# The products up by sevens begin in groups 2 and 3 of the first layer's last round, with ScalarE applying the gate there

## The diff under test

The last two groups of round 2 (four pairs of chunks) are computed by `period`, by sevens, and two plain groups remain ahead of them. The preparation of the first pair and of that round's token sums moves to the plain steps 1 to 7 of round 2; round 3 makes its token sums in the way rounds 4 and 5 do. Since these four pairs belong to layer 1, their `square` must carry the gate: ScalarE squares in place in `relu` and applies `s*x + b` in a second operation, with a semaphore between the two. The queue that loads layer 2's weights waits for the new readers of the old weights.

```diff
+    SEVENS = L2 - 1
+    LAST_PLAIN = 2
+    EARLY = (NG - LAST_PLAIN) * 2
...
         def rounds_left(eng, step, period):
-            for g in range(1, NG):
-                group(step, L2 - 1, g)
+            for g in range(1, LAST_PLAIN):
+                group(step, SEVENS, g)
+            for g in range(LAST_PLAIN, NG):
+                for q in range(2):
+                    period(SEVENS, g, q)
...
         def is_opening(u, g, q):
-            return u == L2 and is_first(g) and q == 0
+            return u == SEVENS and isinstance(g, int) and g == LAST_PLAIN and q == 0
+        def starts(u, g, q):
+            return is_opening(u, g, q) or u > SEVENS and is_first(g) and q == 0
         def pair_of(u, g, q):
-            return PAIRS * (u - L2) + 2 * g + q
+            return PAIRS * (u - L2) + 2 * g + q + EARLY
...
         def preparation(u, g, j):
-            return 4 * (g - 1) + j if u == L2 - 1 and isinstance(g, int) and g else None
+            return 4 * g + j if u == SEVENS and isinstance(g, int) and 4 * g + j else None
+        LAST_PREPARED = 4 * LAST_PLAIN - 1
...
+            with sp.Fori(0, LAST_PLAIN) as g:
                 for j in range(4):
-                    sp.wait_ge(win_lo_done, 4 * g + ((L2 - 1) * STEPS + j + 1))
-                    sp.wait_ge(wout_lo_done, 4 * g + ((L2 - 1) * STEPS + j + 1))
+                    sp.wait_ge(win_lo_done, 4 * g + (SEVENS * STEPS + j + 1))
+                    sp.wait_ge(wout_lo_done, 4 * g + (SEVENS * STEPS + j + 1))
+                    load_weights(1, g, j)
+            for g in range(LAST_PLAIN, NG):
+                for j in range(4):
+                    t = pair_of(SEVENS, g, j // 2)
+                    sp.wait_ge(w_sums_done, 4 * t + 4)
+                    sp.wait_ge(wp_lo_done, 3 * t + 3)
+                    sp.wait_ge(wout_lo_done, 4 * g + (SEVENS * STEPS + j + 1))
                     load_weights(1, g, j)
 
...
-                        made = 4 * (u - L2) + SUM_ORDER.index(x) + 1
+                        made = 4 * (u - SEVENS) + SUM_ORDER.index(x) + 1
                         pe.wait_ge(t_hi_done, made)
                         pe.wait_ge(t_lo_done, made)
                     if isinstance(t, int) and t == 0:
-                        pe.wait_ge(relu_done, STEPS * L2)
+                        pe.wait_ge(relu_done, SEVENS * STEPS + 4 * LAST_PLAIN)
                     elif i == 0:
...
-                products(u, pair_of(u, g, q), q, is_first(g) and q == 0)
+                products(u, pair_of(u, g, q), q, starts(u, g, q))
...
             def prepare(step_number):
-                if step_number in (4, 5):
+                first = 4 * LAST_PLAIN
+                if step_number == 1:
+                    cast_first_row(first, 0)
+                elif step_number == 2:
+                    cast_sums(0, 0)
+                    cast_last(first, 0)
+                elif step_number in (6, 7):
                     act.wait_ge(t_sums_done, 2 * KC)
-                    for x in SUM_ORDER[2 * (step_number - 4):2 * (step_number - 3)]:
-                        cast_sum(L2, x)
-                elif step_number == 8:
-                    act.wait_ge(w_loaded[0], 16 * (NG + 1))
-                    cast_first_row(0, 0)
-                elif step_number == 9:
-                    cast_sums(0, 0)
-                    act.wait_ge(w_loaded[1], 16 * (NG + 1))
-                    cast_last(0, 0)
+                    for x in SUM_ORDER[2 * (step_number - 6):2 * (step_number - 5)]:
+                        cast_sum(SEVENS, x)
...
+            def squares(u, s, c):
                 wait(act, square_done, s)
                 nc.scalar.activation(relu[:], h_sums[:, 2 * c:2 * c + 2].rearrange("p a n -> p (a n)"), ACT.Relu
                                      ).then_inc(relu_done, 1)
                 act.wait_ge(relu_done, s + 1)
                 act.wait_ge(g_lo_done, s - 1)
-                nc.scalar.activation(square[:, c], relu[:], ACT.Square).then_inc(square_done, 1)
+                if u >= L2:
+                    nc.scalar.activation(square[:, c], relu[:], ACT.Square).then_inc(square_done, 1)
+                    return
+                nc.scalar.activation(relu[:], relu[:], ACT.Square).then_inc(gate_link, 1)
+                act.wait_ge(gate_link, s - first_gated + 1)
+                nc.scalar.activation(square[:, c], relu[:], ACT.Identity, bias=gate[:, 1:2], scale=gate[:, 0:1]
+                                     ).then_inc(square_done, 1)
+            first_gated = SEVENS * STEPS + 4 * LAST_PLAIN
...
-                if u > L2 and is_first(g) and q == 0:
-                    act.wait_ge(t_sums_done, 2 * KC * (u - L2 + 1))
+                if u > SEVENS and is_first(g) and q == 0:
+                    act.wait_ge(t_sums_done, 2 * KC * (u - SEVENS + 1))
                     act.wait_ge(m_done, 7 * t)
                     for x in SUM_ORDER:
                         cast_sum(u, x)
                 nc.scalar.copy(h_sums[:, M1], PRODUCTS[0][2]).then_inc(m1_copied, 1)
                 wait_weights(act, u, g, q, 1)
                 if opening:
-                    act.wait_ge(h_ready, STEPS * L2)
+                    act.wait_ge(h_ready, first_gated)
                 cast_first_row(after, 1 - q)
                 cast_sums(t + 1, 1 - q)
                 cast_last(after, 1 - q)
                 act.wait_ge(combined, 4 * t + 3)
-                squares(s, 0)
+                squares(u, s, 0)
                 act.wait_ge(combined, 4 * t + 4)
-                squares(s + 1, 1)
+                squares(u, s + 1, 1)
...
-                n = step_number
-                if n < 2:
-                    for b in (2 * n, 2 * n + 1):
-                        gather(L2, b)
-                elif n < 4:
-                    for x in ((T1, T3), (T2, T4))[n - 2]:
-                        sum_x(L2, x)
-                elif n in (5, 6):
-                    for x in SUM_ORDER[2 * (n - 5):2 * (n - 4)]:
-                        split_sum_lo(L2, x)
-                elif n in (7, 8):
-                    for c in range(2):
-                        dve.wait_ge(w_loaded[c], 16 * (NG + 1))
-                    sum_weights(0, 0, (0, 1) if n == 7 else (2, 3))
-                elif n == 9:
-                    first_parts_lo(1, A11, A12, w_raw[:, 0, 0:CT])
-                elif n == 10:
+                n, first = step_number, 4 * LAST_PLAIN
+                if n == 1:
+                    sum_weights(0, first, range(4))
+                elif n == 2:
+                    first_parts_lo(1, A11, A12, w_raw[:, first, 0:CT])
+                elif n == 4:
                     first_parts_lo(2, S1, S4, w_sums)
-                    first_parts_lo(3, A22, A22, w_raw[:, 1, HT:CT])
-                elif n == 11:
+                elif n == 6:
+                    first_parts_lo(3, A22, A22, w_raw[:, first + 1, HT:CT])
                     dve.wait_ge(wp_lo_done, 2)
-                    for c in range(2, 4):
-                        dve.wait_ge(w_loaded[c], 16 * (NG + 1))
-                    sum_weights(1, 2, range(4))
+                    sum_weights(1, first + 2, range(4))
+                if n in (2, 3):
+                    for b in (2 * n - 4, 2 * n - 3):
+                        gather(SEVENS, b)
+                elif n in (4, 5):
+                    for x in ((T1, T3), (T2, T4))[n - 4]:
+                        sum_x(SEVENS, x)
+                elif n in (6, 7):
+                    for x in SUM_ORDER[2 * (n - 6):2 * (n - 5)]:
+                        split_sum_lo(SEVENS, x)
```

More of the change, by code:

```diff
@@ L218, in block_mixed_stack @@
         wp_lo_done = sem("wp_lo_done")
+        gate_link = sem("gate_link")
         t_sums_done = sem("t_sums_done")
@@ L310, in wait_weights @@
         def wait_weights(eng, u, g, q, pairs):
-            if u == L2:
-                group_of = g + (q + pairs) // 2
+            group_of = (g + (q + pairs) // 2) - (NG if u == SEVENS else 0)
+            if u == L2 or u == SEVENS and group_of >= 0:
                 for j in ((2 * (q + pairs)) % 4, (2 * (q + pairs)) % 4 + 1):
@@ L525, in _ @@
                 general_attention(sp, head, lambda tile: None)
-            with sp.Fori(0, NG) as g:
+            with sp.Fori(0, LAST_PLAIN) as g:
                 for j in range(4):
-                    sp.wait_ge(win_lo_done, 4 * g + ((L2 - 1) * STEPS + j + 1))
-                    sp.wait_ge(wout_lo_done, 4 * g + ((L2 - 1) * STEPS + j + 1))
+                    sp.wait_ge(win_lo_done, 4 * g + (SEVENS * STEPS + j + 1))
[7 more added lines that the diff above has]
+                    sp.wait_ge(wout_lo_done, 4 * g + (SEVENS * STEPS + j + 1))
                     load_weights(1, g, j)
@@ L1028, in step @@
                     prepare(prepared)
-                if not (prepared is not None and prepared == 4 * NG - 5):
+                if prepared != LAST_PREPARED:
                     split_next_win_hi(u, g, j, s)
@@ L1392, in sum_x @@
             def sum_x(u, x):
```

(4 more changed lines are left out.)

## The computation

```python
# q, k, v: (2, 8, 768, 64); x after attention: 1536 tokens x 512; d_ff 2048; all float32
scores = q @ k.T / sqrt(64) - slope * dist        # kept: 8 global keys and 96 local ones
x = softmax(scores) @ v                            # heads side by side: (1536, 512)

h = x @ moe_w_in;  r = maximum(h, 0)               # layer 1
x = (s * (r * r) + b) @ moe_w_out

h = x @ moe2_w_in; r = maximum(h, 0)               # layer 2
out = (r * r) @ moe2_w_out
```

## Baseline

| | us |
|---|---|
| median of 3 runs | 601.89 |
| lowest, highest | 601.6, 602.75 |
| the profiled execution, its own time | 601.6 |
| its span in the trace | 599.8 |
| TensorE (PE) busy | 591.6 (99%) |
| weight loads (PEld) busy | 509.4 (85%) |
| VectorE (DVE) busy | 434.1 (72%) |
| ScalarE (ACT) busy | 378.4 (63%) |
| GpSimd (POOL) busy | 294.3 (49%) |

### Profiler output for the unedited kernel

One profiled execution on the slowest core, in us unless ns is written; L12 is line 12 of the kernel. 1 busy time (PEld: TensorE's weight loads), 2 busy tenths in 40 slices (PEclk: granted clock), 3 DMA queues, 4 the chain that ended last, 5 costly groups with the idle time before them and its releaser, 6 DMA issues.

```text
span 599.8 us, 11694 instructions
## 1 busy us (share of the span) xinstructions
PE 591.6 (99%) x3485; PEld 509.4 (85%) x3485; DVE 434.1 (72%) x936; ACT 378.4 (63%) x769; POOL 294.3 (49%) x223
## 2 busy tenths in 40 slices
PE   7999999999999999999999999999999999999997
PEld 4888888888888888888888889899898989999895
DVE  7878787878778787755664677668876678876664
ACT  5776666666666666654455468565776666775663
POOL 5247555666655565654555354435353442535341
PEclk9999999999999999999999999999999999999999
DMA  6899733223231311023332300000010000100001
GB/s 174 222 262 262 206 112 104 67 74 92 71 97 54 89 52 37 1 72 109 105 100 81 102 2 2 0 0 2 1 72 0 0 2 1 68 4 2 0 0 70
DMA packets 21135, 41.52 MB, mean 69 GB/s; under 512 B 3040, under 2 KB 11488, under 8 KB 21088
## 3 DMA queue, kind: packets, MB, share of 16 engines
q1 hardware_dynamic: 20512, 40.75, 24.2%
q10 hardware_dynamic: 576, 0.20, 0.2%
HBM read 37.80 MB, written 3.15 MB: 68 GB/s over the span
## 4 chain that ended last, share of the span: by engine, by line
PE 96%; DVE 2%; issue 1%; DMA 0%; ACT 0%; DVEq 0%; ACTq 0%
PE ps_y L675 15%; PE ps_y L667 14%; PE ps_y L669 14%; PE ps_h L639 7%; PE ps_h L647 7%; PE ps_h L652 7%; PE ps_h L871 4%; PE ps_h L872 4%; PE ps_h L870 4%; PE ps_b L584 3%; PE ps_b L575 2%; PE ps_s L871 2%; PE ps_s L870 2%; PE ps_s L872 2%; PE ps_y L611 1%; PE ps_b L595 1%
## 5 line engine op out<-in xcount | busy, mean ns | idle before, releaser
L667 PE MATMUL ps_y<-g_hi,wout_hi 128*128 128x512 f32 x384 | 150.2, 391 | 0.1
L669 PE MATMUL ps_y<-g_hi,wout_lo 128*128 128x512 f32 x384 | 149.9, 390 | 0.0
L675 PE MATMUL ps_y<-g_lo,wout_hi 128*128 128x512 f32 x384 | 106.2, 398 | 0.0
L1661 POOL TENSOR_TENSOR wout_lo<-w_raw,wout_hi 128x512 fp32r<-128x512 f32 x48 | 64.6, 1345 | 44.8 <-ACT wout_hi L1017 44.8
L1643 POOL TENSOR_TENSOR k_lo<-qk_raw,qk_hi 128x512 fp32r<-128x512 f32 x31 | 46.0, 1484 | 82.1 <-DVE qk_hi L1168 82.1
L667 PEld LDWEIGHTS ps_y<-g_hi,wout_hi 128*128 128x128 f32 x384 | 72.2, 188 | 15.5 <-issue 0.8
L669 PEld LDWEIGHTS ps_y<-g_hi,wout_lo 128*128 128x128 f32 x384 | 72.2, 188 | 14.0
L675 PEld LDWEIGHTS ps_y<-g_lo,wout_hi 128*128 128x128 f32 x384 | 69.9, 188 | 12.8
L1655 POOL TENSOR_TENSOR win_parts<-w_raw,win_parts 128x512 fp32r<-128x512 f32 x48 | 69.9, 1456 | 15.4 <-ACT win_parts L910 12.3
L1457 DVE TENSOR_SCALAR g_hi<-square,gate 128x512 fp32r<-128x512 f32 x48 | 50.9, 1061 | 35.8 <-ACT square L1043 35.1
L1097 ACT ACTIVATE relu<-h_sums 128x512 f32<-128x512 f32 x48 | 30.4, 633 | 58.5 <-DVE h_sums L1540 56.3
(11 more groups left out here) (185 smaller groups left out, 1452.6 us busy)
## 6 DMA issues: line engine op xcount, KB each, us to landing
w_raw<-w_in SPq DMA_DIRECT2D x32, 512.0 KB, 4.1
qk_raw<-qk_in SPq DMA_DIRECT2D x62, 192.0 KB, 3.3
values<-v_in SPq DMA_DIRECT2D x40, 132.0 KB, 2.4
out<-staged SPq DMA_DIRECT2D x12, 256.0 KB, 2.3
qk_raw<-lead_in SPq DMA_DIRECT2D x5, 192.0 KB, 2.7
w_raw<-lead_in SPq DMA_DIRECT2D x4, 192.0 KB, 3.9
qk_raw<-lead_in SPq DMA_DIRECT2D x4, 128.0 KB, 2.8
w_raw<-lead_in SPq DMA_DIRECT2D x4, 128.0 KB, 2.8
```

Source lines behind the costliest of these rows:

```text
L667: nc.tensor.matmul(ps_y[:, k, 0:n], wout_hi[:, j % 2, k * P:(k + 1) * P], g, start=bank_read is not None, stop=False)
L669: nc.tensor.matmul(ps_y[:, k, 0:n], wout_lo[:, j % 2, k * P:(k + 1) * P], g, start=False, stop=False)
L675: nc.tensor.matmul(ps_y[:, k, 0:n], wout_hi[:, j % 2, k * P:(k + 1) * P], g_lo[:, j % 2, 0:n], start=False, stop=stop).then_inc(down_done, 1)
L1661: nc.gpsimd.tensor_tensor(wout_lo[:, j % 2], raw[:, CT:], wout_hi[:, j % 2], ALU.subtract).then_inc(wout_lo_done, 1)
```

## Expected

The prediction took TensorE's matmul work to bound the kernel where the change acts: 601.9 - 2.05 saved over four pairs + 0.15 given back = 600.0 us, range 599.2 to 601.6.

## On the chip

Run time went up by 1.1%.

The changed kernel takes 608.4 us (607.55 to 610.06) against 601.89 us: slower, ratio 1.0106, 95% interval 1.0094 to 1.0118. The profiled execution of after took 608.99 us. Of the six executions, three ran at an average granted clock of 0.997 and took 607.6 to 607.8 us, and three at 0.992 to 0.994 and took 609.0 to 610.1 us; the profiled one is of the latter.

The account below looks back on a forecast made before the run.

Parts of the forecast that it names:

- TensorE bounds the kernel, so its work counts: Where the change acts, TensorE is busy in every slice and holds 96% of the chain of waits; its matmuls set the time.
- 0.51 us saved a pair: Four pairs in groups 2 and 3 of the third round: 10.67 us plain against 10.15 us by sevens, 2.05 us in all.
- The preparation moves off the path; VectorE and ScalarE are busy little more than half: Preparation goes to earlier steps of VectorE and ScalarE, busy 11.1 and 10.5 of 20 us in the plain stretch; no cost.
- The opening cost TensorE nothing, and moves forward: The opening moves forward with the preparation; before, it cost TensorE nothing (67 matmuls in its 10.2 us).
- Two more operations a pair on ScalarE still fit: Gate in the converted pairs: two operations of about 0.63 us, 1.3 us on top of some 6.5 of 10.2 us.
- 0.15 us for token sums at the start of layer 2: Layer 2's first round makes token sums at its own start, where the matmul rate looks slightly lower: 0.15 us given back.
- The clock: TensorE's granted clock was read as 1.00 in the stretches used; no clock loss was priced.
- The way to the other side: Relu, square and gate in series delay products down: 1.27 us in each of four pairs, plus 5.1 us; slower 0.09.

## Looking back

### Why the prediction was wrong

The prediction said 600.0 us, with 2.05 us saved by TensorE, 0.15 us given back, and everything else off the path. The kernel took 608.4 us.

The main cause: the change made work on other engines late at two places where TensorE needs it at once, and the two stalls of 2.62 us (at the end of a branch) and 2.28 us (at the start of layer 2), each with a stretch at half clock behind it, cost 4.8 and 4.07 us in the profiled execution. With VectorE applying the gate ahead of the preparation in two steps the kernel took 604.81 us, with ScalarE's added gate operation left out (so without `s` and `b` in half of the round) 605.05 us, and with both 601.47 us.

- **"TensorE bounds the kernel, so its work counts."** Right for before, where it had no wait between 260 and 425 us. It held for the four converted pairs: they run with TensorE full. It did not hold at the two places above.
- **"0.51 us saved a pair."** The right mechanism, a little too large. From start to start a plain pair takes 10.88 us and a pair by sevens 10.43 us, so 0.45 us a pair and 1.80 us in all. Counting the instructions of 20 us windows overstated both rates, since those cut by the window's edges count; the 509 matmuls in 80 us by sevens give 66/509 x 80 = 10.37 us, and the prediction took that lower rate for a sign of slower starts of rounds.
- **"The preparation moves off the path; VectorE and ScalarE are busy little more than half."** This step failed first. The preparation is VectorE's and ScalarE's work on weight sums and token sums for the products by sevens; in each plain step (one chunk of 128 hidden units) VectorE does it ahead of the gate of that chunk. What it had prepared in eleven steps, all behind the end of a large branch, went into seven, the first three of them inside that branch. In step 2 it made the low half of the gate's result (`g_lo`) end at 276.69 us instead of 272.04 us. That is the last thing TensorE waits for inside the branch, and behind the branch TensorE stood idle for 2.62 us with no releaser. Putting the gate ahead of the preparation in two steps removed the stall; delaying the same gate in the kernel of before, with nothing else of the change, brought a stall of 2.44 us at the same place and 608.91 us. The reading is that instructions behind the branch arrive only after a pause, which does not show while TensorE has matmuls left to do: with `g_lo` 3.7 to 4.0 us ahead of its matmul there was no gap, with 0.06 us there was one. With both stalls removed, VectorE is busy for 36.74 of 38 us in the steps with preparation, and TensorE loses 1.51 us there to a late gate in the steps that still prepare first: most of the 1.80 us saved.
- **"The opening cost TensorE nothing, and moves forward."** Right: the first pair by sevens takes 7.73 us in both kernels.
- **"Two more operations a pair on ScalarE still fit."** This step failed second. They fit by busy time (about 30 of 39 us). But they stand in a chain in which each comes behind the one before: ScalarE's gate, its casts of weights, GpSimd's differences (the low parts of the weights), VectorE's weight sums, its differences of token blocks, their casts and low parts, and TensorE's products with these. At the start of a round that chain had some 0.4 us to spare. The gates took 0.82 us each, some 1.7 us a pair with their handshakes, GpSimd's first difference behind them took 2.10 us instead of 1.30, and the weight sums began 2.39 us later relative to TensorE's first product of layer 2; TensorE waited 2.28 us. Without the gates that wait was gone and the kernel took 605.05 us.
- **"0.15 us for token sums at the start of layer 2."** Mis-sized: this start cost 4.07 us in the profiled execution, the stall that the gates caused. The rounds behind it, which make their sums in the same way but without the gate, lose 0.1 us at most.
- **The clock** was taken as constant. In the profiled execution it fell to half behind each stall and cost 1.6 to 1.8 us each time, on top of the wait. By the averages it did not do so in every execution: with the stall at the end of the branch removed and that of 2.28 us left, three executions at an average clock of 1.000 took 603.8 to 604.3 us and three at 0.997 took 605.3 to 605.4 us.
- **The way to the other side** that was named (relu, square and gate too late for the products down, about 605 us) had the right suspect and the wrong reader: no product down of the four pairs waited; the first token products of layer 2 did.

Left open: whether the 1.51 us would come back if the gate stood ahead of the preparation in all seven steps. With that order in two of them, these two lost nothing; of the other five, three lost 0.30, 0.71 and 0.50 us.

### What to carry to other kernels

An engine that is full has no slack to show; look instead at how long before it is needed each of its inputs is ready, and above all at the starts of rounds and the ends of branches, and compare what a change adds with that distance, not with idle shares. Keep late work away from the last wait ahead of a jump: put preparation behind the jump, or behind the operation that the full engine waits for. Price a new wait of a full TensorE with the clock's loss behind it: here, in the profiled execution, 2.3 to 2.6 us of waiting became 4 to 4.8 us.

### What the hardware showed

- At the end of a branch TensorE stood idle for 2.62 and 2.44 us without any releaser when its last wait ahead was late, and not at all when that was early. Where the last input came as late in straight code, the next product up started 1.04 us behind the matmul that read it, against 3.82 us at the end of the branch. VectorE, in the kernel of before, stood idle for 2.33 us at the end of the same branch. The Trainium skill, "Runtime: NRT & Kernel Launch", section "Instruction fetch mechanics", says that a taken branch to a target outside the instruction pages at hand has to wait for a fetch by DMA. The traces agree in the place; that the pause is this fetch was not shown by itself.
- In the profiled execution of after TensorE's granted clock was 1.00 up to the waits of 2.28 and 2.62 us and 0.50 or 0.51 in the stretches behind them. Behind a wait of 1.86 us, in the profiled execution of the kernel that makes the differences of token blocks ahead of the weight sums, it stayed at 1.00; that kernel took 603.5 us where its clock averaged 1.000, and 605.0 to 605.9 us at 0.997 to 0.994.
- VectorE's first half of the gate took 0.55 us alone and 1.51 us at 273.02 us, while GpSimd was busy with the difference that began at 272.86 us:

```profile
272.86 1.39 POOL L1682 TENSOR_TENSOR wout_lo<-w_raw,wout_hi 128x512 fp32r<-128x512 f32 x1 [1.52 <-ACT wout_hi L1039]
```

The Trainium skill, "SBUF — State Buffer", section "SBUF: two separate sides", describes a port pair that VectorE and GpSimd share as an exclusive lock: for VectorE operations of certain kinds (a two-port mode, or two inputs in SBUF) the engine that starts first holds it for its whole instruction, and the other is blocked. The trace agrees in kind: GpSimd started first, and VectorE's operation ended at 274.53 us, 0.28 us after GpSimd's at 274.25 us. That VectorE's operation was of such a kind, no run here shows. So work moved onto VectorE next to GpSimd's can take longer than it does alone.
